# Dispatch split into two halves per batch, in a chain of attention and two expert layers on one core

### What does this kernel compute?

```python
# attention: B, H, S, DH = 4, 8, 576, 64
def phi(x):
    proj = einsum('bhsd,df->bhsf', x, w_phi)
    proj = proj - max(abs(proj), axis=-1, keepdims=True)
    return concatenate([exp(proj), exp(-proj)], axis=-1)
q_p, k_p = phi(q), phi(k)
num = einsum('bhsf,bhfd->bhsd', q_p, einsum('bhsf,bhsd->bhfd', k_p, v))
x = num / (einsum('bhsf,bhf->bhs', q_p, k_p.sum(2)) + 1e-6)     # -> (N, D) = (2304, 512)

# first expert layer: 8 experts, 4 slots each, F = 1024
logits = x @ phi                                    # (2304, 32)
d = exp(logits - logits.max(0)); d /= d.sum(0) + 1e-9
slot_input = d.T @ x                                # the dispatch
slot_out[e] = maximum(slot_input[e] @ w1[e], 0) @ w2[e]
c = exp(logits - logits.max(1)); c /= c.sum(1) + 1e-9
x = c @ slot_out

# second expert layer: P = 8 rounds of row and column scaling of exp(x @ w_gate)
out = sum_e P[:, e:e+1] * (maximum(x @ w1b[e], 0) @ w2b[e])
```

### What was edited?

- The transposed tokens lie in two tiles: the first 256 tokens of each batch (8 token tiles), and the other 320 (10 tiles). Transposes, logits and `lgp_ready` go half by half. SyncE loads four of the nine slots in that room after the first half and the rest after the second.
- The exponentials of the dispatch are taken before the transposition back to tokens, with one maximum per slot and batch straight from PSUM; a factor per batch and slot is put on when the four batches are added. The logits' own transposition (for the combine weights) comes behind the slot sums.
- Chunks 39 to 41 go to three slots in the room of tokens that are no longer needed once the slot sums are done (`spart_ready`); `hs1`, `hT0` and `hT1` move to the three slots that these chunks used before.
- The host lays the second weights of both layers so that a transfer of them has 4 KB rows and not two of 2 KB.
- Attention's order on TensorE and VectorE changes, and the fillers between the last products go from 8, 26 and 34 to 2, 10 and 10.

```diff
+HALF = [2 * P, S - 2 * P]
+XT_TILES = [[BT * b + j for b in range(B) for j in range(2)], [BT * b + j for b in range(B) for j in range(2, BT)] + list(range(BT * B, NT))]
+SWAPPED = 3
...
+    if NSLOT <= n < NSLOT + SWAPPED:
+        return n, 1
     return SLOT_ORDER[n % NSLOT], n // NSLOT + 1
...
-    xT = at("xT", [P, KT, N], XT0)
+    xT = [at("xT0", [P, KT, B, HALF[0]], XT0), at("xT1", [P, KT, B, HALF[1]], XT0 + KT * B * HALF[0] * 4)]
...
+    hs1, hT0, hT1 = [at(name, shape, SL0 + SLOT * SLOT_ORDER[i])
+                     for i, (name, shape) in enumerate((("hs1", [P, F]), ("hT0", [P, FT, P]), ("hT1", [P, FT, P])))]
...
-            if n >= NSLOT:
+            if s >= NSLOT:
+                eng.wait_ge(spart_ready, 1)
+            elif n >= NSLOT:
...
-                eng.dma_start(wslot[s][:, :].rearrange("p (i d) -> p i d", i=2), w2_c[4 * hf + g, r]).then_inc(slot_loaded[s], 16)
+                eng.dma_start(wslot[s][:, :], moe_w2[4 * hf + g, r]).then_inc(slot_loaded[s], 16)
...
             for n in range(BASE_SLOTS - LATE_EARLY, BEFORE_LATE):
                 if n == BASE_SLOTS + 2:
+                    sp.wait_ge(lgp_ready, 1)
+                elif n == BASE_SLOTS + 2 + KT * B * HALF[0] * 4 // SLOT:
                     sp.wait_ge(lgp_ready, 2)
                 load_chunk(sp, n)
...
-            act.wait_ge(lgp_ready, 2)
-            A(lg[:, S // 2:S], ps[5][:, :S // 2], ACT.Copy)
-            A(lg[:, S:S + LEFT], ps[5][:, S // 2 - LEFT:S // 2], ACT.Copy).then_inc(lg_act, 1)
-
-            act.wait_ge(d_shift, 1)
-            A(d_tok[:, :, :], d_tok[:, :, :], ACT.Exp).then_inc(d_exp, 1)
...
+            act.wait_ge(cmax_found, 1)
+            A(ex_l[:, :HALF[0]], ps[4][:, :HALF[0]], ACT.Exp, bias=sm[:, 1:2], accum_out=sm[:, 2:3]).then_inc(d_exp, 1)
+            A(ex_l[:, HALF[0]:S], ps[5][:, :HALF[1]], ACT.Exp, bias=sm[:, 1:2], accum_out=sm[:, 3:4])
+            A(ex_l[:, S:S + LEFT], ps[5][:, HALF[1] - LEFT:HALF[1]], ACT.Exp, bias=sm[:, 1:2]).then_inc(d_exp, 1)
...
                 if own:
                     largest(u, 0, 2)
+                    shift(u, 0, 2)
                 if prev:
                     divide(u - 1, 1)
-                if own:
-                    shift(u, 0, 2)
-                if prev:
                     divide(u - 1, 2)
                 if own:
                     largest(u, 1, 0)
+                    largest(u, 1, 1)
                 if prev:
                     divide(u - 1, 3)
                 if own:
                     shift(u, 1, 0)
-                    largest(u, 1, 1)
...
                 if own:
                     project(u, 0, 2)
+                    project(u, 1, 0)
                 if prev:
                     numer(u - 1, 1)
                     numer(u - 1, 2)
...
                 if own:
-                    project(u, 1, 0)
+                    project(u, 1, 1)
                 if prev:
                     numer(u - 1, 3)
-                else:
-                    keep_warm(8, ps[6])
-                if own:
-                    project(u, 1, 1)
-                if prev:
                     numer(u - 1, 4)
...
             for nh in range(2):
-
-                tiles = BT * (B - 1) + 3 if nh == 0 else NT
-                pe.wait_ge(xt_act, (tiles + 1) // 2)
+                for T in XT_TILES[nh]:
+                    n = xt_order.index(T)
+                    if T // BT == B - 1:
+                        pe.wait_ge(divided, NI * (U - 1) + T % BT + 1)
+                    elif T == NT - 1:
+                        pe.wait_ge(divided, NI * U)
+                    if n >= 4:
+                        pe.wait_ge((xt_act, xt_dve)[n % 2], (n - 4) // 2 + 1)
+                    for kt in range(KT):
+                        ins = TR(xt_bank(T)[:, P * kt:P * kt + P], x_sb[:, T, P * kt:P * kt + P], ident[:, :])
+                    ins.then_inc(xt_ready, 1)
+                tiles = len(XT_TILES[0]) if nh == 0 else NT
+                pe.wait_ge(xt_act, tiles // 2)
                 pe.wait_ge(xt_dve, tiles // 2)
                 for kt in range(KT):
                     for g in range(B):
-                        col = S * g + half * nh
-                        ins = M(ps[4 + nh][NS * g:NS * g + NS, :half], phi_sb[:, kt, :], xT[:, kt, col:col + half], start=(kt == 0), stop=(kt == KT - 1))
+                        ins = M(ps[4 + nh][NS * g:NS * g + NS, :HALF[nh]], phi_sb[:, kt, :], xT[nh][:, kt, g, :], start=(kt == 0), stop=(kt == KT - 1))
                 ins.then_inc(lgp_ready, 1)
...
+            by_token(ex_l).then_inc(dtok_ready, 1)
+            pe.wait_ge(cmax_stored, 1)
+            TR(ps[0][0:1, 0:P], sm[:, 0:1], ident[:, :]).then_inc(cmax_row, 1)
+            keep_warm(6, ps[3])
+            pe.wait_ge(d_stored, 1)
...
+            ins.then_inc(spart_ready, 1)
+            pe.wait_ge(lg_act, 1)
+            by_token(lg).then_inc(ltok_ready, 1)
+            keep_warm(2, ps[3])
...
-                        keep_warm((0, 8, 26, 34)[fc], ps[2])
+                        keep_warm((0, 2, 10, 10)[fc], ps[2])
...
+    for name in ("moe_w2", "moe2_w2"):
+        laid[name] = laid[name].reshape(E, FT // 2, 2, P, D).transpose(0, 1, 3, 2, 4).reshape(E, FT // 2, P, 2 * D)
```

More of the change, by code:

```diff
@@ L119, in build @@
     (lg, ex_l, l_tok, d_tok), R1 = run(C3 - N * 4, [
-        ("lg", [P, S + LEFT], FP32), ("ex_l", [P, S], FP32), ("l_tok", [P, NT, NS], FP32), ("d_tok", [P, NT, NS], FP32)])
+        ("lg", [P, S + LEFT], FP32), ("ex_l", [P, S + LEFT], FP32), ("l_tok", [P, NT, NS], FP32), ("d_tok", [P, NT, NS], FP32)])
     SL0 = (nc.sbuf_usable_end - base - BASE_SLOTS * SLOT) // 32 * 32
@@ L123, in build @@
     wslot = [at(f"wslot{i}", [P, F], SL0 + SLOT * i if i < BASE_SLOTS else XT0 + SLOT * (i - BASE_SLOTS) if i < BELOW
-                else SL0 - SLOT if i == BELOW else C3 - N * 4 - 2 * D * 4)
-             for i in range(NSLOT)]
+                else SL0 - SLOT if i == BELOW else C3 - N * 4 - 2 * D * 4 if i < NSLOT else X0 + P * 4 + D * 4 + F * 4 + SLOT * (i - NSLOT))
+             for i in range(NSLOT + SWAPPED)]
+    hs1, hT0, hT1 = [at(name, shape, SL0 + SLOT * SLOT_ORDER[i])
+                     for i, (name, shape) in enumerate((("hs1", [P, F]), ("hT0", [P, FT, P]), ("hT1", [P, FT, P])))]
     w2hl = [at(f"w2hl{i}", [P, 2, FT, D], SL0 + i * 2 * FT * D * 4, FP32R) for i in range(2)]
@@ L129, in build @@
     w1late = [at(f"w1late{j}", [P, F // 2], SL0 + LATE_AT * SLOT + j * F // 2 * 4) for j in range(16)]
-    (spart, sinT, hs0, hs1, hT0, hT1, so0, so1, cT4, csp, aq), R2 = run(X0, [
-        ("spart", [P, D], FP32), ("sinT", [P, KT, NS], FP32), ("hs0", [P, F], FP32), ("hs1", [P, F], FP32),
-        ("hT0", [P, FT, P], FP32), ("hT1", [P, FT, P], FP32), ("so0", [P, D], FP32), ("so1", [P, D], FP32),
+    (spart, sinT, hs0, _), R2 = run(X0, [
+        ("spart", [P, D], FP32), ("sinT", [P, KT, NS], FP32), ("hs0", [P, F], FP32), ("hs1_was", [P, SWAPPED * F], FP32)])
+    (so0, so1, cT4, csp, aq), R2 = run(R2, [
+        ("so0", [P, D], FP32), ("so1", [P, D], FP32),
         ("cT4", [P, 5, P], FP32), ("csp", [P, NT, 4, NS], FP32), ("aq", [P, F // 4], FP32)])
@@ L143, in build @@
     w1_c = moe_w1.rearrange("e (kt p) f -> e kt p f", p=P)
-    w2_c = moe_w2.rearrange("e (c i p) d -> e c p i d", p=P, i=2)
     w1b_c = moe2_w1.rearrange("e (kt p) f -> e kt p f", p=P)
-    w2c_c = moe2_w2.rearrange("e (c i p) d -> e c p i d", p=P, i=2)
-    w2b_c = moe2_w2.rearrange("e (c p) d -> e c p d", p=P)
     ctx = ExitStack()
@@ L159, in build @@
         q_loaded, k_loaded, v_loaded = sem("q_loaded"), sem("k_loaded"), sem("v_loaded")
-        slot_loaded = [sem(f"slot_loaded{i}") for i in range(NSLOT)]
+        slot_loaded = [sem(f"slot_loaded{i}") for i in range(NSLOT + SWAPPED)]
         pj_ready = sem("pj_ready")
@@ L172, in build @@
         xt_ready, xt_act, xt_dve = sem("xt_ready"), sem("xt_act"), sem("xt_dve")
-        lgp_ready, lg_act, lg_dve = sem("lgp_ready"), sem("lg_act"), sem("lg_dve")
+        lgp_ready, lg_act = sem("lgp_ready"), sem("lg_act")
+        dtok_ready, group_scaled, group_summed = sem("dtok_ready"), sem("group_scaled"), sem("group_summed")
         ltok_ready, ltok_shift = sem("ltok_ready"), sem("ltok_shift")
@@ L178, in build @@
         cmax_spread, cmax_stored = sem("cmax_spread"), sem("cmax_stored")
-        d_shift, d_exp, dsum_ready, dsum_inverted = sem("d_shift"), sem("d_exp"), sem("dsum_ready"), sem("dsum_inverted")
+        d_exp, d_stored, dsum_ready, dsum_inverted = sem("d_exp"), sem("d_stored"), sem("dsum_ready"), sem("dsum_inverted")
         spart_ready, spart_stored = sem("spart_ready"), sem("spart_stored")
@@ L219, in hidden_bank, with xt_bank @@
             return ps[ft % HB]
+        xt_order = XT_TILES[0] + XT_TILES[1]
+        def xt_bank(T):
+            return ps[xt_order.index(T) % 4]
         def xt_psum(T):
             if T < BT * B:
-                return ps[T % 4][:, :].rearrange("p (k s) -> p k s", k=KT)
```

(125 more changed lines are left out.)

### What does the profiler show before the change?

How to read it: one execution, slowest core, us unless ns; L and a number is a source line. 1 busy time by engine, 2 the same in 40 slices (tenths; PEclk the granted TensorE clock), 3 DMA queues, 4 the chain that set the end, 5 groups by cost and what they waited for, 6 DMA issues and landing times.

```text
span 1101.0 us, 19053 instructions
## 1 busy us (share of the span) xinstructions
PE 1086.3 (99%) x7865; PEld 889.1 (81%) x7865; DVE 481.5 (44%) x939; ACT 312.0 (28%) x669; POOL 8.4 (1%) x20
## 2 busy tenths in 40 slices
PE   8999999899999999999999999999999999999998
PEld 8999964577688888888888888888888888888886
DVE  6898852235553433334334333442343324433332
ACT  5566531222122333223212222222132212222210
POOL 1000000000000000000000000000000000000000
PEclk9999999999999999999999999999999999999999
DMA  7676349948531010011001100110011001000111
GB/s 258 225 267 228 112 159 359 384 165 249 158 96 39 20 49 10 1 29 39 11 1 29 49 1 3 34 43 1 1 39 39 1 1 40 18 1 32 45 48 48
DMA packets 39957, 91.65 MB, mean 83 GB/s; under 512 B 5184, under 2 KB 5440, under 8 KB 39872
## 3 DMA queue, kind: packets, MB, share of 16 engines
q1 hardware_dynamic: 39872, 90.42, 24.7%
HBM read 82.02 MB, written 4.72 MB: 79 GB/s over the span
## 4 chain that ended last, share of the span: by engine, by line
PE 96%; DMA 2%; ACT 1%; DVE 1%; issue 0%; SPq 0%; POOL 0%; POOLq 0%; ACTq 0%
PE ps L1111 24%; PE ps L1110 24%; PE ps L1109 24%; PE pj L1091 6%; PE pj L795 4%; PE ps L826 4%; PE ps L857 3%; PE ps L972 1%; PE ps L1044 1%; DMA wslot<-in_moe_w_dram 1%; PE ps L810 1%; PE ps L1004 1%; PE pj L910 1%; DMA w1late<-in_moe_w_dram 1%; PE pj L780 1%; PE ps L780 1%
## 5 line engine op out<-in xcount | busy, mean ns | idle before, releaser
L1111 PE MATMUL ps<-w2hl,hsp 128*128 128x512 f32 x1152 | 452.1, 392 | 0.0
L1110 PE MATMUL ps<-w2hl,hsp 128*128 128x512 f32 x1152 | 450.6, 391 | 0.0
L1109 PE MATMUL ps<-w2hl,hsp 128*128 128x512 f32 x1152 | 449.2, 390 | 0.1
L715 DVE SCALAR_TENSOR_TENSOR hsp<-pj,hsp 128x384 fp32r<-128x384 f32 x382 | 191.0, 552 | 523.1 <-ACT hsp L465 523.1
L465 ACT ACTIVATE hsp<-pj 128x384 fp32r<-128x384 f32 x382 | 162.3, 492 | 650.5 <-PE pj L1091 650.5
L1111 PEld LDWEIGHTS ps<-w2hl,hsp 128*128 128x128 f32 x1152 | 216.2, 188 | 45.9
L1109 PEld LDWEIGHTS ps<-w2hl,hsp 128*128 128x128 f32 x1152 | 216.4, 188 | 43.6 <-issue 1.3
L1110 PEld LDWEIGHTS ps<-w2hl,hsp 128*128 128x128 f32 x1152 | 216.2, 188 | 42.0
L723 DVE SCALAR_TENSOR_TENSOR acc<-ps,p_cur,acc 128x512 f32<-128x512 f32 x126 | 93.6, 743 | 12.8 <-PE ps L1111 12.8
L1091 PE MATMUL pj<-ct,a_cur 128*128 128x384 f32 x288 | 68.2, 338 | 0.0
L1091 PEld LDWEIGHTS pj<-ct,a_cur 128*128 128x128 f32 x288 | 53.2, 187 | 9.4
(11 more groups left out here) (153 smaller groups left out, 512.0 us busy)
## 6 DMA issues: line engine op xcount, KB each, us to landing
wslot<-in_moe_w_dram SPq DMA_DIRECT2D x68, 512.0 KB, 7.0
w1late<-in_moe_w_dram SPq DMA_DIRECT2D x56, 256.0 KB, 5.4
w2raw<-in_moe_w_dram SPq DMA_DIRECT2D x56, 256.0 KB, 2.6
vb<-in_v_dram SPq DMA_DIRECT2D x8, 650.0 KB, 4.0
qT<-in_q_dram SPq DMA_DIRECT2D x8, 576.0 KB, 3.8
out_dram<-acc SPq DMA_DIRECT2D x16, 256.0 KB, 2.0
kT<-in_k_dram SPq DMA_DIRECT2D x7, 576.0 KB, 6.1
a_all<-ast SPq DMA_DIRECT2D x28, 128.0 KB, 2.3
```

What stands on the lines that cost most here:

```text
L715: V.scalar_tensor_tensor(out=hsp[par][:, 1, ft, :], in0=hidden_bank(n, ft)[:, :CH], scalar=0.0, in1=hsp[par][:, 0, ft, :].bitcast(FP32), o ...
L1109: M(ps[4 + tt][:, :], hi, w[:, 0, ft, :], start=(ft == 0), stop=False)
L1110: M(ps[4 + tt][:, :], hi, w[:, 1, ft, :], start=False, stop=False)
L1111: ins = M(ps[4 + tt][:, :], lo, w[:, 0, ft, :], start=False, stop=(ft == FT - 1))
```

### What were the times without the change?

| what | value |
|---|---|
| median of three runs | 1102.73 us (1101.96 to 1103.21) |
| profiled execution, its own time | 1102.92 us |
| its span | 1101.0 us |
| TensorE busy | 1086.3 us, 99% of the span |
| VectorE / ScalarE busy | 44% / 28% |
| granted TensorE clock | 1.0 |
| HBM read / written | 82.02 MB / 4.72 MB |

### Did it help?

The kernel now needs 0.65% more time.

The changed kernel took 1109.96 us (1107.03 to 1110.95, four runs), the kernel before 1102.35 us beside it: a ratio of 1.0065, interval 1.0051 to 1.0078. It is 7.6 us slower. The profiled execution is the fastest of the four, 1107.03 us, with a span 4.2 us longer than that of before.

What follows compares the result with a forecast made beforehand. The prediction took weight transfers, not TensorE's dispatch work, to set the end. Gains of 4.3 + 0.8 + 0.6 = 5.7 us gave a forecast of 1097.0 us, range 1092.5 to 1100.6.

Steps and rivals of the forecast that it cites:

- from the slot sums to the weights' matmul: In the dispatch: the slot sums stay near 164.6 us, then three substitute slots open; no added time put on this stretch.
- the stream 4.3 us ahead: Weight transfers: token-room slots open 3.7 us earlier, and the gap in the 96 GB/s slice gives 0.6 us more.
- The term that was mis-sized: attention: Attention's new order, lumped with the second weights' wider rows: 0.6 us of gain together, an estimate without a pricing row.
- The rival that was named: the clock: Behind 201.5 us: fewer fillers drop the clock to 1.2 GHz, doubling 7.5 us of TensorE work; 1104.5 us; slower had 0.04.
- The first four chunks of the tokens' room: Transfers into the token tiles' room: the first four slots open at about 149 us, and their 5.4 us fill the hole.
- The two waits for the last copies of a half: In the dispatch's logits: each half waits some 0.9 us for its last copies, the second costing the same once more.
- the softmax and sums give back: In the dispatch: the shorter softmax chain gives back 1.8 us, so the slot sums still end near 164.6 us.
- the sum: Whole kernel: 4.3 us from the stream, 0.8 from 46 fewer fillers, 0.6 from wider rows and attention's order: 5.7 us gain.
- The wide rows: Second weights' transfers: wider rows, together with attention's new order, gain 0.6 us, with no row that prices it.

### Why was the prediction wrong?

**The main cause.** The changed kernel was 7.6 us slower (6.7 us when both were run again) because two changed orders cost some 10 us and hide a gain of 3.2 us. The larger cost is a place in ScalarE's order: the store of the slot sums stands behind an exponential that has to wait, and TensorE waits with it. With that store put in front alone the kernel took 1102.82 us in place of 1108.72, 5.9 us less; with a copy on VectorE put in front too it took 1102.73, so that copy brought nothing to speak of. The other cost is attention's new order: with the old one alone the kernel took 1103.75 us, 5.0 us less. With all of these put back it took 1098.81 us, 9.9 us less, beside 1101.99 us of the kernel before.

**The step that failed first: from the slot sums to the weights' matmul.** The prediction let the slot sums end near 164.6 us and put at nothing what the change does to the way from there to the weights' matmul, 2.5 us in the kernel before; it asked only when transfers may start. It did not follow ScalarE's program across the move: the change puts the logits' transposition behind the slot sums, but the exponential that needs it stayed in front of the store of the sums. The store was ready at 167.15 us and began at 171.13 us. The stretch took 7.0 us in place of 2.5. The Trainium skill states in "TensorE: Matmul & The Clock Gate", section "Architectural detail: the array is 16× 32×32, not 1× 128×128", that ScalarE's queue is strictly first in, first out; the trace agrees: ScalarE was idle for 7.25 us ahead of that exponential, and for the last 3.4 us of them the ready store stood behind it.

**Why that wait reaches the end.** The prediction had the stream 4.3 us ahead to its last chunk. But from chunk 42 on (counted from 0) a transfer needs a slot whose matmuls are done, so the rest of the stream hangs on the begin of the weights' matmul. That begin came at 174.16 us, the SyncE queue stood up to 8.5 us for a used chunk (2.8 with both orders put back), and from 173.3 to 178.0 us the transfers moved 0 GB/s. From that begin to the end of the first product of the second layer it took 41.4 us in the changed kernel and 41.1 with both orders put back; a microsecond lost ahead of it is lost at the end.

**The term that was mis-sized: attention.** The prediction lumped attention's order with the wide rows and gave them 0.6 us of gain together. The dispatch began at 143.9 to 147.1 us in the five traces with the new order and at 141.2 to 143.6 us in the three with the old; the mean is 145.6 against 142.5, so 3.1 us of loss, and in the medians 4 to 5 us. The traces show two things. At the start TensorE was busy for 0.94 to 0.99 of the 2 us from 8 to 10 us with the new order and for 1.86 to 2.00 with the old, because a projection that waits for VectorE now stands in front of the fillers; in two of the five traces the clock fell behind it, to 0.57 until 14 us in one. And there are pauses between matmuls of one group, at which the program has no wait: 3.5 to 5.2 us in sum with the new order, 0.9 to 2.7 with the old. Three of them stand at the same places of the program in all five traces, near 84, 101 and 117 us, and two of these also in the trace with both orders put back, which speaks for something tied to the place in the program. What makes them was not settled, nor why the new order has more of them.

**The rival that was named: the clock.** The prediction said that fewer fillers might let the clock fall behind 201.5 us. It fell, but elsewhere, behind the wait that the change made: 0.57 from 172 to 176 us, after TensorE had been busy for 0.20 of 4 us. With 32 more fillers in that wait and no order changed the time was 1105.05 us, 3.7 us less. In the traces 1.7 to 3.0 us of that lie between the slot sums and the second layer, where the clock now stayed at 1.00; the rest lies near 290 us and is not shown to come from these fillers. So the clock is a part of the wait's price and not the main cause. With the orders put back and the few fillers kept, the clock was 1.00 from 160 to 216 us: the fewer fillers between the last products were no cause. The Trainium skill, in "TensorE: Matmul & The Clock Gate", section "HAM oscillation — how this bites in real kernels", tells of a gap for a transfer that lets the clock fall; here the gap came from an order on ScalarE, with the same end.

**What was right.** The first four chunks of the tokens' room go out early: the first is issued at 150.4 us, where it was 154.8 before. (The 155.65 us that the prediction took for this start are the third chunk's.) The two waits for the last copies of a half cost 0.88 and 0.87 us as estimated, and the softmax and sums give back 0.9 us of it (1.8 was said). With both orders put back the kernel gained 3.2 us, where the sum said 5.7. In that trace the stretch under the stream is 5.1 us shorter, but the weights' matmul still begins 2.0 us later than before (169.21 against 167.21): 0.9 us of this lie ahead of the dispatch, and of the 2.2 us that the second half of the logits added only 0.9 came back. How the gain divides among halves, room, wide rows and fillers was not measured.

**The wide rows.** While the stream is full, the kernel before moved 385 to 388 GB/s, the changed one 409 to 411. Here the windows view of the kernel before, then that of the kernel after (window, its length, busy time and instructions of PE, PE's weight loads, DVE, ACT and POOL, then granted clock, DMA share, GB/s):

```profile
188.00:196.00 8.00, 7.67 (x67) 4.16 (x59) 1.35 (x4) 2.55 (x5) 0.00 (x0) 1.00 1.04 385
196.00:204.00 8.00, 7.38 (x64) 4.43 (x65) 0.00 (x0) 0.00 (x0) 0.00 (x0) 1.00 1.05 388
```

```profile
188.00:196.00 8.00, 8.00 (x76) 3.30 (x68) 2.08 (x3) 1.79 (x3) 0.00 (x0) 1.00 1.02 410
196.00:204.00 8.00, 8.00 (x73) 3.92 (x69) 1.35 (x4) 2.56 (x5) 0.00 (x0) 1.00 1.03 409
```

Each trace also has the other width. In the kernel before, the four chunks behind the first layer's 64 (the second layer's first weights) had 4 KB rows already, and the DMA slice that carries only them, 206.15 to 208.5 us, moved 409 GB/s. In the kernel after, the late weights behind about 219 us still have 2 KB rows (window, length, busy time and instructions of PE, clock, DMA share, GB/s):

```profile
220.00:224.00 4.00, 4.00 (x18) 1.00 1.05 384
224.00:228.00 4.00, 4.00 (x21) 1.00 1.05 387
```

So the rate goes with the width of the rows. That is 1.28 us for a 512 KB chunk in place of 1.36, an estimate of 1.7 us over the 22 chunks of second weights that wait for used slots. The prediction put the wide rows at a part of 0.6 us, with no row to price them. They were not run alone, so their share of the time is argued from the rates. The Trainium skill says in "DMA: Bandwidth & Descriptors", section "Why small descriptors are slow (HBM only)", that each packet costs about three cycles beside its 32-byte beats; by that, an estimate that takes a row for a packet, 4 KB rows would be 2.3% faster than 2 KB rows. The rates measured here differ by 6%.

**The last 2.1 us of the profiled spans** lie at about 290 us, where TensorE waits for a late chunk and the clock falls once more. The timeline of the kernel after, 270 to 312 us (the bracket gives the wait ahead of the row), and its windows (columns as for the late weights above):

```profile
291.79 1.85 PE L1065 MATMUL ps<-w1late,sT 128*32 128x512 f32 x6 [1.76 <-DMA w1late<-in_moe_w_dram]
```

```profile
288.00:292.00 4.00, 2.24 (x16) 0.99 1.02 328
292.00:296.00 4.00, 4.00 (x14) 0.58 0.53 201
```

The wait was 0.53 us in the kernel before and 2.0 us in the kernel with both orders put back, there at a clock of 1.00; with more fillers in the dispatch it was 0.2 us. The clock fell there in three of the eight traces, all with attention's new order. It changes from execution to execution and was not isolated.

### What carries over to other kernels?

When a piece of work is moved later, follow every engine's program past it: whatever waits for the moved result now holds up all that stands behind it on that engine, ready or not. Ask of a transfer stream which event its tail waits for; a start brought forward is worth nothing while that event comes later. And undo each order by itself: here a gain of 3.2 us was covered by two losses of 5 and 6 us, of which the smaller looked like 1.2 us in the first pair of traces.

### What did the runs show of the hardware?

- A wait of 3.8 us on TensorE was followed by a granted clock of 0.57 over the next 4 us; in it eight small matmuls took 1.40 us, against 0.97 us at the full clock, and the weights' matmul took 14.73 us (15.92 in another execution) against 13.87.
- Loads from HBM with 4 KB rows ran at 407 to 412 GB/s where those with 2 KB rows ran at 383 to 389, both widths in the trace of the kernel before and in that of the changed one.
- TensorE paused up to 1.9 us in the middle of a group of matmuls that has no wait in the program, and three such pauses stood at the same places of the program in five traces; the profile files them as "issue".
